# Re-ordering the second half of a prologue on four engines

## What was changed

Calls are moved within the programs of GpSimd, TensorE, VectorE and ScalarE. No call is added or dropped, and no instruction, buffer or semaphore is changed.

```diff
@@ GpSimd
                 normalize_band(1)
                 pool_v(1)
+                low_in(0)
+                normalize_band(2)
                 pool_v(2)
-                normalize_band(2)
                 normalize_band(3)
                 pool_v(3)
-                low_in(0)
                 low_in(1)
+                low_in(2)
                 pool_q(4)
-                low_in(2)
                 low_out(0)
@@ TensorE
                 turn_band(2)
                 turn_pooled(2)
+                outputs(2)
                 turn_band(3)
                 turn_pooled(3)
-                outputs(2)
                 outputs(3)
@@ VectorE
                 band_inverses(2)
+                pooled_inverses(2)
+                combine(0)
                 band_inverses(3)
-                pooled_inverses(2)
-                pooled_inverses(3)
-                combine(0)
                 split_x(0)
                 combine(1)
+                pooled_inverses(3)
                 split_x(1)
                 combine(2)
+                split_x(2)
                 combine(3)
-                split_x(2)
                 split_x(3)
@@ ScalarE
                 copy_band(1)
                 copy_pooled(1)
+                round_in(0)
                 pooled_exp(2)
                 upsample(0)
                 band_exp(3)
+                normalize_early(2)
+                upsample(1)
+                round_x(0)
+                copy_band(2)
                 pooled_exp(3)
-                round_in(0)
-                normalize_early(2)
+                copy_pooled(2)
+                round_x(1)
                 normalize_early(3)
-                round_x(0)
-                upsample(1)
-                copy_band(2)
-                copy_pooled(2)
+                round_in(1)
+                upsample(2)
                 copy_band(3)
                 copy_pooled(3)
-                round_x(1)
-                round_in(1)
-                upsample(2)
+                round_x(2)
+                round_in(2)
+                upsample(3)
+                round_x(3)
                 act.preload_act_table_set(MISH_TABLES)
-                upsample(3)
-                round_x(2)
-                round_x(3)
-                round_in(2)
                 mish(0)
```

## What the kernel has to compute

```python
q_d = q.reshape(B, H, Sd, factor, D).mean(axis=3)     # k_d, v_d likewise; factor = 4
out_up = np.repeat(sm_attn(q_d, k_d, v_d), factor, axis=2)
mask = np.abs(pos[:, None] - pos[None, :]) < factor
scores = np.where(mask, scale * np.matmul(q, k.transpose(0, 1, 3, 2)), -1e9)
attn = softmax(scores)                                # row maximum taken off, then exp, then / (sum + 1e-9)
attn_out = out_up + np.matmul(attn, v)
x = attn_out.transpose(0, 2, 1, 3).reshape(B * S, H * D)
h = x @ w_in
g = h * np.tanh(np.log1p(np.exp(h)))                  # mish
out = g @ w_out
```

## The kernel as it stood

| what | value |
|---|---|
| median of 3 runs | 477.56 us |
| profiled execution, its own time | 477.56 us |
| profiled execution, span | 475.8 us |
| TensorE (PE) busy | 464.7 us, 98% |
| VectorE (DVE) busy | 242.8 us, 51% |
| ScalarE (ACT) busy | 229.0 us, 48% |
| GpSimd (POOL) busy | 188.8 us, 40% |
| granted TensorE clock | 1.00 |
| TensorE busy from 9 to 16 / 16 to 20 / 20 to 24 us | 5.99 / 2.69 / 2.82 us |
| TensorE busy from 24 to 27 / 27 to 31 / 31 to 36 us | 2.67 / 3.77 / 4.58 us |
| share of the DMA engines from 9 to 36 us | 1.02 to 1.07 |

### Profiler output for the unedited kernel

The page is one execution under the profiler, slowest core; times in us unless marked ns, Lnnn a source line. Parts: engine busy times, 40 slices in busy tenths (PEclk is TensorE's granted clock), DMA queues, the critical chain, the costliest instruction groups (busy, mean ns, idle before and its releaser), DMA issues.

```text
span 475.8 us, 10914 instructions
## 1 busy us (share of the span) xinstructions
PE 464.7 (98%) x4288; PEld 413.9 (87%) x4288; DVE 242.8 (51%) x509; ACT 229.0 (48%) x485; POOL 188.8 (40%) x248
## 2 busy tenths in 40 slices
PE   7799999999999999999999999999999999999996
PEld 5679989989999988889988989999899999998885
DVE  4864644646565536565355354676733444435440
ACT  2877656726454434653354544665464444433001
POOL 4787898613332133232222022534566666620000
PEclk9999999999999999999999999999999999999999
DMA  8999531234133422441011131221113111000001
GB/s 242 296 337 371 155 84 58 84 89 156 50 86 115 112 73 66 154 112 61 23 36 59 61 117 54 57 60 68 35 51 115 45 44 45 1 1 30 37 1 67
DMA packets 26035, 44.10 MB, mean 93 GB/s; under 512 B 2944, under 2 KB 12416, under 8 KB 25984
## 3 DMA queue, kind: packets, MB, share of 16 engines
q1 hardware_dynamic: 25984, 43.40, 29.4%
HBM read 38.67 MB, written 4.72 MB: 91 GB/s over the span
## 4 chain that ended last, share of the span: by engine, by line
PE 90%; DMA 2%; ACT 2%; DVE 2%; SPq 2%; issue 1%; POOL 1%; DVEq 0%; ACTq 0%
PE banks L931 41%; PE banks L916 26%; PE banks L1058 12%; PE banks L873 2%; DMA v_in<-in_v 2%; PE banks L854 2%; PE banks L828 2%; PE banks L798 2%; PE banks L838 1%; PE banks L813 1%; SPq L453 0%; SPq L447 0%; ACT L1656 0%; DVE banks L1195 0%; SPq L435 0%
## 5 line engine op out<-in xcount | busy, mean ns | idle before, releaser
L931 PE MATMUL banks<-w_out_high,g_high 128*128 128x512 f32 x288 | 115.1, 400 | 0.5 <-ACT stage L1485 0.5
L931 PE MATMUL banks<-w_out_low,g_high 128*128 128x512 f32 x288 | 113.3, 393 | 0.0
L931 PE MATMUL banks<-w_out_high,g_low 128*128 128x512 f32 x288 | 112.2, 390 | 0.0
L638 POOL TENSOR_TENSOR prob<-prob,small 128x432 f32<-128x432 f32 x24 | 21.9, 914 | 179.5 <-DVE small L1174 179.5
L916 PE MATMUL banks<-x_high,w_in_high 128*128 128x384 f32 x256 | 88.4, 345 | 0.4 <-DVE x_low L1202 0.2
L916 PE MATMUL banks<-x_high,w_in_low 128*128 128x384 f32 x256 | 86.2, 337 | 0.0
L916 PE MATMUL banks<-x_low,w_in_high 128*128 128x384 f32 x256 | 85.9, 336 | 0.0
L1265 DVE CAST g_high<-banks 128x384 fp32r<-128x384 f32 x72 | 39.9, 554 | 72.7 <-ACT banks L1477 68.8
L931 PEld LDWEIGHTS banks<-w_out_high,g_low 128*128 128x128 f32 x288 | 54.1, 188 | 12.2
L931 PEld LDWEIGHTS banks<-w_out_high,g_high 128*128 128x128 f32 x288 | 54.1, 188 | 10.4 <-ACT stage L1485 1.0
L931 PEld LDWEIGHTS banks<-w_out_low,g_high 128*128 128x128 f32 x288 | 54.2, 188 | 8.1
(11 more groups left out here) (112 smaller groups left out, 747.2 us busy)
## 6 DMA issues: line engine op xcount, KB each, us to landing
v_win<-in_v_win SPq DMA_DIRECT2D x24, 256.0 KB, 2.9
v_in<-in_v SPq DMA_DIRECT2D x32, 168.0 KB, 3.6
k_t<-in_k SPq DMA_DIRECT2D x16, 290.0 KB, 4.1
q_t<-in_q SPq DMA_DIRECT2D x24, 192.0 KB, 3.6
k_win<-in_k_win SPq DMA_DIRECT2D x20, 216.0 KB, 3.6
w_in_raw<-in_w_in SPq DMA_DIRECT2D x16, 256.0 KB, 8.0
w_out_raw<-in_w_out SPq DMA_DIRECT2D x16, 256.0 KB, 6.5
sides_raw<-in_w_in SPq DMA_DIRECT2D x16, 256.0 KB, 3.0
```

The source lines that it names most:

```text
L638: nc.gpsimd.tensor_tensor(x, x, s["inv"][:, 0:W].rearrange("p (t o) -> p t o", o=1).broadcast_to([P, W, KW]), ALU.mult).then_inc(band_norm ...
L931: last = nc.tensor.matmul(acc[:, t], x[:, g % GB, rows], w[:, tile], start=(f == 0 and i == 0), stop=(f == FT - 1 and i == 2))
```

## Expected

A chain of dependent steps over four engines was taken to bound the kernel; first product 0.9 us later, the 0.23 gap absorbed, gave +0.6, with the possible weight-tile stall about +0.9 us: 478.4 us, range 476.0 to 480.2.

## Timing with the edit

The edit cost 0.59% of the run time.

The changed kernel takes 480.2 us (median of 12 runs, 478.07 to 481.05); in the same comparison the kernel before takes 476.24 us (median of 12, 475.19 to 477.92). The ratio of the comparison is 1.0059, with a 95% interval of 1.0044 to 1.0074, so the change makes the kernel slower by 0.6%, or 2.8 us.

The account below looks back on a forecast made before the run.

Parts of the forecast that it names:

- The gain, an earlier turn of unit 2 by 1.2 us: Before the first products: pooling of v of unit 2 leaves the path, so unit 2's turn can run about 1.2 us earlier.
- ScalarE as the limit between the copies: About 4.9 us of ScalarE work from unit 2's first copy to unit 3's last makes the first product 0.9 us later.
- A stall for the first weight tile, half a microsecond: ScalarE rounds this tile ahead of the exps; a late load could stall it up to a microsecond; half that was given.
- TensorE at full clock throughout: Once first products begin, TensorE runs almost without a gap; the forecast gives no term for a fall of its clock.
- The gap of 0.23 us being absorbed: TensorE's gap at 29.05 us, after the first products begin, is absorbed, reducing a 0.9 us later start to +0.6 us.

## Looking back

### Why the prediction was right in its direction and short in its size

The forecast was 478.4 us, slightly slower, with 79% on a move within 0.5%. Measured were 480.2 us and a ratio of 1.0059 (1.0044 to 1.0074), so the direction was right, the time is at the upper end of the range, and the move is just beyond the half per cent that was held likeliest. The move itself was mis-sized: 0.9 us were forecast, and measured were 2.8 us by the ratio.

The main cause of the slowdown is TensorE's clock. The new order puts the turns, copies and outputs of units 2 and 3 in series, TensorE idles more, and its clock then falls to half for a stretch (0.68 on the mean from 27 to 31 us, where it was 1.00 before). With the order of the change kept and only two filler matmuls, on zeros, put into TensorE's waits, the clock stayed at 1.00 in the trace and the ratio fell from 1.0059 to 1.0011 (0.9997 to 1.0026). The runs of the kernel before say the same for a program that doesn't change: of 31, the 22 with a mean clock of 0.998 or more have a median of 476.7 us, the 9 below it 478.3.

- **The gain, an earlier turn of unit 2 by 1.2 us: the wait was read rightly, but that TensorE must be free as well was left out.** Before, the turn did wait 1.17 us for the normalization on GpSimd. After, the normalization came at 19.98 instead of 21.39 us, and the turn at 22.03 instead of 22.41. Counted from the last shift of the prologue (VectorE, unit 3), which itself came 0.46 us later, the turn is 0.84 us earlier (3.86 against 4.70). More wasn't to be had in that execution: TensorE had stood 1.67 us in the outputs of unit 0 without a semaphore to wait for, and then ran its filler until 22.2. With the normalization moved ahead alone, in the old kernel, it came 2.0 us earlier, TensorE was busy until 23.27, and the kernel took 1.0010 of the time before (0.9991 to 1.0028).
- **ScalarE as the limit between the copies: right that its order delays, wrong that it works without a wait.** Said were 4.9 us of ScalarE's work from the first copy of unit 2 to the last of unit 3. Measured were 5.3 us (22.62 to 27.92), near to it by luck: 4.3 us of work and 1.0 us of waiting: 0.75 ahead of the upsample of unit 2 and 0.28 for the turns of unit 3, since the outputs of unit 2 now stand between. So the work was put 0.6 us too high and the waits at nothing. The first copy began at 22.62, not 21.4, and the first product at 29.28, not 27.3. The outputs of unit 3 took 1.30 us of TensorE (27.98 to 29.28), not 1.0. Either order alone makes this series. With TensorE's new order alone in the old kernel the ratio was 1.0053; with it put back in the changed kernel, where ScalarE's upsample of unit 2 stood ahead of the copies of unit 3, it was 1.0071. With both taken away it was 1.0028.
- **A stall for the first weight tile, half a microsecond: not found in the changed kernel.** Its rounding began at 17.62 us, right behind the copy ahead of it. In the trace of the changed kernel with the pooled exp of unit 3 put back it did wait for the load, for 0.33 us. Of the half microsecond only 0.3 had gone into the sum: 0.6 and 0.5 would be 1.1, not 0.9.
- **TensorE at full clock throughout: the step that failed.** The sum took every duration from rows at a clock of 1.00 and had no term for its fall. Against the kernel with fillers, which has the same order, the outputs of unit 3 and what is around them take 3.14 instead of 2.77 us (26.14 to 29.28, 24.84 to 27.61), and from the first product to the first second product pass 8.52 instead of 7.55 us. That is 0.37 + 0.97 = 1.3 of the 2.1 us that the change lost between the last shift of the prologue and the first second product, the first matmul of g with w_out. The profiled execution was mild in this: its mean clock of 0.996 is the highest of the 12, whose mean is 0.993. An estimate from these: 0.7% of 478 us is 3.3 us that the half level takes at most in a run, and 1.9 in the profiled one.
- **The gap of 0.23 us being absorbed: right, and more was.** The forecast took TensorE to run almost without a gap behind the first products. But it was busy for 4.58 of the 5 us from 31 to 36 before, with a stop of 0.42 us in it, and for all 5 after. In the kernel with fillers the first product comes 1.5 us later than before, counted from that same shift (10.22 against 8.72 us), and the first second product only 0.23 later (17.77 against 17.54). With the clock held, most of what the order costs is given back by waits that were there anyway. By the times the order costs somewhat more: the 9 of 11 runs with fillers whose mean clock was 0.998 or more have a median of 477.6 us, 0.9 above the 18 such runs of the kernel before beside them (476.7).

So of the 2.1 us of the two traces, 1.3 are the clock and 0.23 the order at full clock. The last half microsecond lies between that shift and the outputs of unit 2, which follow it by 6.24 us in the changed kernel and by 5.69 with the fillers. TensorE's stop in the outputs of unit 0 was 1.67 us in the one and 1.12 in the other, and ScalarE then waits for those outputs. This part is read from one trace of each kernel and isn't isolated.

Why TensorE stopped there is argued, not isolated. From 9 to 28 us the stops were all in the outputs of units 0 and 2, no semaphore answers for them, and data loads kept the DMA engines busy throughout (share 1.04 and more up to 27 us). One thing the traces share: in all nine cases, in six traces, the stop ended 2.4 to 2.8 us after a transfer on the queue for instructions (q8 in the profile) began. In the kernel before one began at 15.7 us and TensorE went on at 18.44, in the changed kernel at 16.7 and 19.41. In the three traces without a stop in the outputs of unit 0 that transfer began at 11.9 to 12.9 us, over 3 us ahead of these outputs. So the stops look like a wait for instructions, and their length like a matter of when the transfer began; the profile doesn't say whose instructions they were, and no run varied it. The Trainium skill, "Runtime: NRT & Kernel Launch", Instruction fetch mechanics, says that each engine's instructions are fetched in blocks by a DMA queue of its own and that the cost of a block is "mostly hidden". Stops of 0.3 to 1.8 us here, if they are that, are not hidden.

### What to carry to other kernels

- When two units go through the same copy-and-turn steps, look for every engine whose order puts one unit's outputs ahead of the other's turns or copies. One such place is enough to lose the overlap, and undoing only one of two shows nothing.
- A re-ordering that lets TensorE idle more can cost more by the clock than by the wait, where the matmuls behind it are what the kernel waits for. Read the granted clock by stretches, and price the matmuls behind a wait at both levels. A filler matmul in the wait tells the two apart.
- Ahead of moving a step forward, check that the engine which uses it is free by then.

### What was not expected of the hardware

TensorE's clock fell in the changed kernel after no single wait longer than 1.54 us behind 20 us, and with TensorE's order put back after none longer than 1.78; TensorE was busy for 1.74 of 3 us (24 to 27) in the one and for 1.95 of 4 (20 to 24) in the other. With TensorE's new order alone in the old kernel it waited 2.32 us and was busy for 1.39 of 4. The kernel before, with 2.82 of 4 and 2.67 of 3, kept 1.00. But the kernel with TensorE's order and the upsample both put back was also busy for 1.95 of 4 us, with a wait of 1.77, and kept 1.00 in its profile. Nor is the clock the same in each run of one program: the changed kernel with the pooled exp of unit 3 put back had a mean clock of 1.00 in one of 12 runs, with 476.39 us, and 0.988 to 0.996 in the others, with 478.03 to 481.02 us.
